# The last quad of the experts written out behind the loops, its last outputs in a PSUM bank of their own

## The edit

The loops of VectorE, ScalarE and GpSimd run over all quads but the last, and the last quad follows behind them as code of its own. In it nothing is split, copied or gathered for a quad to come, and TensorE's small product is gone. The last unit's second layer writes to a bank of its own, `ps_l`; ScalarE moves two of its four pieces and VectorE the other two. GpSimd copies the row index of the last quad ahead of its waits. The declarations of `quads_before`, `idx_l`, `ps_l` and `yb_moved` are left out here.

```diff
@@ GpSimd
-        n = count_of_quads(pool)
+        n = quads_before_last(pool)
         with pool.Fori(0, n) as j:
             pool.wait_ge(ring_ready, 4 * j + 8)
             keep_rows(j + 2, j + 3)
...
-        pool.wait_ge(scattered, 16 * n + 16)
+
+        nc.gpsimd.tensor_copy(idx_l[:], ids[:, bass.ds(n, 1)]).then_inc(idx_ready, 1)
+        landed = pool.alloc_register("landed")
+        pool.reg_mov(landed, n)
+        for _ in range(4):
+            pool.reg_add(landed, landed, landed)
+        copied()
+        pool.wait_ge(ey_used, n + 2)
+        pool.reg_add(landed, landed, 32)
+        pool.wait_ge(yb_moved, 1)
+        nc.gpsimd.indirect_dma_start(
+            out[:, :], bass.IndirectOffsetOnAxis(ap=idx_l[:, 0:1], axis=0), yv, None,
+            bounds_check=last_token, oob_is_err=False).then_inc(scattered, 16)
+        pool.wait_ge(scattered, landed)
         pool.wait_ge(x_in, 16 * n + 48)
@@ VectorE
         link(nc.vector.tensor_scalar(quads[:], quads[:], 2, None, ALU.logical_shift_right))
+        link(nc.vector.tensor_scalar(quads_before[:], quads[:], 1.0, None, ALU.subtract))
...
-        n = count_of_quads(dve)
-        with dve.Fori(0, n) as j:
+        n = quads_before_last(dve)
+
+        def quad(j, last):
+
             mine_j = xres[:, bass.ds(j, 1), :].rearrange("p o d -> p (o d)")
             for s in range(4):
                 dve.wait_ge(ey_done, 4 * j + s + 1)
-                turn_hidden(4 * j + s + 2)
-                if s == 0:
-                    dve.wait_ge(xk_ready, j + 2)
-                dve.wait_ge(xu_ready, 4 * j + s + 1)
-                split(s)
+                if not (last and s == 3):
+                    turn_hidden(4 * j + s + 2)
+                if not last:
+                    if s == 0:
+                        dve.wait_ge(xk_ready, j + 2)
+                    dve.wait_ge(xu_ready, 4 * j + s + 1)
+                    split(s)
...
+            if last:
+                for k in range(2, 4):
+                    moved = nc.vector.tensor_copy(yb[H2 * 3:P, DQ * k:DQ * (k + 1)], ps_l[H2 * k:H2 * (k + 1), 0:DQ])
+                moved.then_inc(yb_moved, 1)
             dve.wait_ge(ey_left, 4 * j + 5)
             dve.wait_ge(scattered, 16 * j + 16)
             dve.wait_ge(gate_step, 2 * j + 2)
+            if last:
+                dve.wait_ge(yb_moved, 1)
             nc.vector.scalar_tensor_tensor(
                 out=yv, in0=yb[:], scalar=gate[:, 0:1], in1=mine_j[:, 0:DM], op0=ALU.mult, op1=ALU.add)\
                 .then_inc(ey_used, 1)
+
+        with dve.Fori(0, n) as j:
+            quad(j, False)
+        quad(n, True)
@@ ScalarE
             for s in range(4):
                 u = 4 * j + s
-                act.wait_ge(h_done, u + 2)
-                take_rows(u + 2, (s + 2) % 4)
-                act.wait_ge(ht_ready, u + 1)
-                relu()
+                if not (last and s == 3):
+                    act.wait_ge(h_done, u + 2)
+                    if not (last and s == 2):
+                        take_rows(u + 2, (s + 2) % 4)
+                    act.wait_ge(ht_ready, u + 1)
+                    relu()
...
-                for k in range(4):
-                    last = nc.scalar.activation(yb[H2 * s:H2 * (s + 1), DQ * k:DQ * (k + 1)],
-                                                ps_y[H2 * k:H2 * (k + 1), 0:DQ], ACT.Copy)
-                last.then_inc(ey_left, 1)
+
+                at_end = last and s == 3
+                own_y = ps_l if at_end else ps_y
+                for k in range(2 if at_end else 4):
+                    moved = nc.scalar.activation(yb[H2 * s:H2 * (s + 1), DQ * k:DQ * (k + 1)],
+                                                 own_y[H2 * k:H2 * (k + 1), 0:DQ], ACT.Copy)
+                moved.then_inc(ey_left, 1)
+
+        with act.Fori(0, n) as j:
+            quad(j, False)
+        quad(n, True)
@@ TensorE
-            pe.wait_ge(h_act, end)
             if e + 1 < E:
+                pe.wait_ge(h_act, end)
                 pe.wait_ge(w_in_e[(e + 1) % WS], 32 * ((e + 1) // WS + 1))
                 pe.wait_ge(xu_ready, end + 1)
                 first_layer((e + 1) % WS)
+                pe.wait_ge(ht_ready, end)
+                pe.wait_ge(ey_left, end)
+                second_layer(ws, ps_y)
             else:
-                nc.tensor.matmul(ps_h[0:H2, 0:H2], xuT[:, 0:H2], ident[:, 0:H2], start=True, stop=True).then_inc(h_done, 1)
-            pe.wait_ge(ht_ready, end)
-            pe.wait_ge(ey_left, end)
-            second_layer(ws)
+                pe.wait_ge(ht_ready, end)
+                pe.wait_ge(ey_left, end)
+                second_layer(ws, ps_l)
```

More of the change, by code:

```diff
@@ L290, in program @@
     quads = sb("quads", [P, 1], I32)
+    quads_before = sb("quads_before", [P, 1], I32)
     left_out = sb("left_out", [P, E])
@@ L299, in program @@
     idx_s = sb("idx_s", [P, 1], I32)
+    idx_l = sb("idx_l", [P, 1], I32)
     xg = sb("xg", [P, XW])
@@ L320, in program @@
     ps_y = ps[:, 4]
+    ps_l = ps[:, 5]
     ps_x = ps[:, 7]
@@ L359, in program @@
     xu_ready = sem("xu_ready"); h_done = sem("h_done"); h_act = sem("h_act"); ht_ready = sem("ht_ready")
+    yb_moved = sem("yb_moved")
     ey_done = sem("ey_done"); ey_left = sem("ey_left"); ey_used = sem("ey_used"); scattered = sem("scattered")
@@ L401, in bound, with quads_before_last @@
         return eng.value_load(endi[0:1, e:e + 1], min_val=2 * (e + 1), max_val=MAXU)
-    def count_of_quads(eng):
-        return eng.value_load(quads[0:1, 0:1], min_val=E // 2, max_val=MAXQ)
+    def quads_before_last(eng):
+        return eng.value_load(quads_before[0:1, 0:1], min_val=E // 2 - 1, max_val=MAXQ - 1)
     block = ctx.enter_context(nc.Block())
@@ L960, in _, with quad @@
         act.wait_ge(bounds_ready, 1)
-        n = count_of_quads(act)
-        with act.Fori(0, n) as j:
+        n = quads_before_last(act)
+        def quad(j, last):
             for s in range(4):
                 u = 4 * j + s
-                act.wait_ge(h_done, u + 2)
-                take_rows(u + 2, (s + 2) % 4)
-                act.wait_ge(ht_ready, u + 1)
-                relu()
+                if not (last and s == 3):
[4 more added lines that the diff above has]
+                    relu()
                 if s == 2:
@@ L1222, in first_layer, with second_layer @@
             last.then_inc(h_done, 1)
-        def second_layer(ws):
+        def second_layer(ws, into):
             for f in range(FT):
                 for k in range(4):
-                    last = nc.tensor.matmul(ps_y[H2 * k:H2 * (k + 1), 0:DQ], hT[:, f * H2:(f + 1) * H2],
+                    last = nc.tensor.matmul(into[H2 * k:H2 * (k + 1), 0:DQ], hT[:, f * H2:(f + 1) * H2],
                                             w2[:, ws, f, k * DQ:(k + 1) * DQ], start=(f == 0), stop=(f == FT - 1))
@@ L1252, in _ @@
                 first_layer((e + 1) % WS)
-            else:
-                nc.tensor.matmul(ps_h[0:H2, 0:H2], xuT[:, 0:H2], ident[:, 0:H2], start=True, stop=True).then_inc(h_done, 1)
-            pe.wait_ge(ht_ready, end)
-            pe.wait_ge(ey_left, end)
-            second_layer(ws)
+                pe.wait_ge(ht_ready, end)
+                pe.wait_ge(ey_left, end)
+                second_layer(ws, ps_y)
+            else:
+                pe.wait_ge(ht_ready, end)
+                second_layer(ws, ps_l)
             start = end
```

## The program it belongs to

```python
def _moe2_ref(x, w_skip, w_gate, w1, w2):        # x is 3072 x 384, w1 8 x 384 x 1024, w2 8 x 1024 x 384
    do_compute = x @ w_skip > 0
    out = x.copy()
    xc = x[do_compute]
    logits = xc @ w_gate
    e_idx = np.argmax(logits, axis=1)
    probs = np.exp(logits - logits.max(-1, keepdims=True))
    probs /= probs.sum(-1, keepdims=True) + 1e-09
    gate_w = probs[np.arange(len(xc)), e_idx]
    y = np.zeros_like(xc)
    for e in range(8):
        mask = e_idx == e
        h = np.maximum(xc[mask] @ w1[e], 0.0)
        y[mask] = gate_w[mask, None] * (h @ w2[e])
    out[do_compute] = xc + y
    return out
```

## Where the time went without the edit

| what | value |
|---|---|
| time, median of 3 executions | 930.04 us (926.02 to 931.64) |
| time of the profiled execution | 928.17 us |
| span of the profiled execution | 926.4 us |
| mean granted TensorE clock | 0.994 of full speed |
| TensorE (matmul) busy | 888.9 us, 96% of the span |
| VectorE busy | 510.6 us, 55% |
| ScalarE busy | 222.1 us, 24% |
| GpSimd busy | 113.4 us, 12% |
| busy from 905.0 to 912.3 us | TensorE 6.03, VectorE 3.89, ScalarE 4.22, GpSimd 2.27 us |
| busy from 912.3 to 926.4 us | TensorE 0.00, VectorE 2.15, ScalarE 0.95, GpSimd 3.66 us |

### Its profile

The page is one execution under the profiler, slowest core; times in us unless marked ns, Lnnn a source line. Parts: engine busy times, 40 slices in busy tenths (PEclk is TensorE's granted clock), DMA queues, the critical chain, the costliest instruction groups (busy, mean ns, idle before and its releaser), DMA issues.

```text
span 926.4 us, 30457 instructions
## 1 busy us (share of the span) xinstructions
PE 888.9 (96%) x13544; PEld 586.2 (63%) x13544; DVE 510.6 (55%) x1286; ACT 222.1 (24%) x586; POOL 113.4 (12%) x151
## 2 busy tenths in 40 slices
PE   5989999999999999999999999999999989999993
PEld 4965666666566666656656665666555557777772
DVE  7968754868467847735762676222111326666563
ACT  3121211120121022112111311211011015655552
POOL 2010100011010110011000101000100132332333
PEclk9999999999999999999999999999999999999997
DMA  9930004002200410050006000000480012464411
GB/s 351 352 126 2 28 20 154 26 4 92 81 29 1 159 41 2 1 180 21 1 1 197 4 1 18 36 2 1 124 336 1 18 54 82 183 238 171 169 35 33
DMA packets 20639, 78.20 MB, mean 84 GB/s; under 512 B 3768, under 2 KB 11605, under 8 KB 17600
## 3 DMA queue, kind: packets, MB, share of 16 engines
q1 hardware_dynamic: 10896, 61.46, 18.2%
q10 hardware_dynamic: 6912, 9.55, 2.9%
q0 software_dynamic: 2736, 5.75, 2.1%
HBM read 64.69 MB, written 12.23 MB: 83 GB/s over the span
## 4 chain that ended last, share of the span: by engine, by line
PE 90%; DMA 4%; POOL 1%; DVE 1%; issue 1%; ACT 0%; SPq 0%; POOLq 0%; DVEq 0%; ACTq 0%
PE ps L1178 21%; PE ps L1165 21%; PE ps L1154 21%; PE ps L1220 6%; PE ps L1228 6%; PE ps L1003 3%; PE ps L1066 2%; DMA out<-sig,idx_s 2%; PE ps L1119 2%; DMA prod<-in_turned_moe_w_out 1%; PE ps L1080 1%; PE ps L1048 1%; PE ps L1036 1%; PE ps L1095 1%; PE ps L1108 1%
## 5 line engine op out<-in xcount | busy, mean ns | idle before, releaser
L1154 PE MATMUL ps<-xT,shared 128*128 128x384 f32 x576 | 203.9, 490 | 0.7 <-ACT xT L919 0.7
L1165 PE MATMUL ps<-xT,shared 128*128 128x384 f32 x576 | 204.5, 491 | 0.0
L1178 PE MATMUL ps<-wo,prod 128*128 128x393 f32 x576 | 199.8, 498 | 0.0
L736 DVE TENSOR_TENSOR prod<-sig,ps 128x384 f32<-128x384 f32 x96 | 53.2, 554 | 237.0 <-PE ps L1165 236.5
L1178 PEld LDWEIGHTS ps<-wo,prod 128*128 128x128 f32 x576 | 106.7, 190 | 74.4 <-issue 0.6
L1154 PEld LDWEIGHTS ps<-xT,shared 128*128 128x128 f32 x576 | 107.4, 190 | 72.1 <-issue 0.8
L1165 PEld LDWEIGHTS ps<-xT,shared 128*128 128x128 f32 x576 | 107.0, 190 | 70.2
L924 ACT ACTIVATE sig<-ps 128x384 f32<-128x384 f32 x96 | 47.1, 491 | 279.5 <-PE ps L1154 279.5
L1220 PE MATMUL ps<-arena,xuT 128*32 128x256 f32 x1248 | 78.7, 383 | 6.4 <-ACT xuT L951 3.4
L683 DVE TENSOR_TENSOR arena<-arena 128x30 f32<-128x30 f32 (+14 forms) x240 | 79.8, 332 | 8.2
L681 DVE TENSOR_TENSOR arena<-arena 128x30 f32<-128x30 f32 (+14 forms) x240 | 79.3, 330 | 6.4
(11 more groups left out here) (174 smaller groups left out, 704.5 us busy)
## 6 DMA issues: line engine op xcount, KB each, us to landing
arena<-in_moe_w SPq DMA_DIRECT2D x16, 1536.0 KB, 11.2
arena<-in_kq SPq DMA_DIRECT2D x7, 1536.0 KB, 9.5
x_scratch<-x ACTq DMA_DIRECT2D x24, 196.5 KB, 4.1
arena<-in_kn SPq DMA_DIRECT2D x8, 576.0 KB, 3.9
shared<-in_v SPq DMA_DIRECT2D x8, 576.0 KB, 11.2
arena<-in_kr SPq DMA_DIRECT2D x8, 576.0 KB, 5.3
out<-x ACTq DMA_DIRECT2D x24, 192.0 KB, 4.2
prod<-in_turned_moe_w_out SPq DMA_DIRECT2D x1, 2304.0 KB, 12.8
```

The source lines that it names most:

```text
L736: nc.vector.tensor_tensor(prod[:, f, :], sig[:, f % 2, :], ps_m[3 - f % 2][:, 0:CT], ALU.mult)\
L1154: last = nc.tensor.matmul(ps_m[f % 2][:, 0:CT], wg[:, a, f * P:(f + 1) * P], xT[:, a, :], start=(a == 0), stop=(a == KT - 1))
L1165: last = nc.tensor.matmul(ps_m[3 - f % 2][:, 0:CT], wv[:, a, f * P:(f + 1) * P], xT[:, a, :], start=(a == 0), stop=(a == KT - 1))
L1178: last = nc.tensor.matmul(ps_m[t][:, 0:XW], prod[:, a, t * P:(t + 1) * P], wo[:, a, :], start=(a == 0), stop=(a == NF - 1))
```

## Measured

The kernel needs nearly the same time, 0.45% less.

Over five executions of each kernel the changed one took 925.16 us (923.69 to 926.98) and the kernel before 930.04 us (926.02 to 931.64). The ratio is 0.9955, with a 95% interval of 0.9937 to 0.9973: about 4.9 us less by the medians, a small gain that is clear of the noise. The profiled executions took 923.69 us after (span 921.8 us) and 928.17 us before (span 926.4 us), and the spans differ by 4.6 us.

A forecast was written before the change was run, and what follows sets the result against it. TensorE paces the 32-row units until its last second layer, then a serial chain runs to the end. Multiply-add 1.05 us earlier plus 3.2 to 3.8 us off the scatter's wait: 4.2 to 4.8 us less, 925.5 us (921.5 to 929.5).

The forecast's parts named there:

- The change leaves TensorE's end where it is: End of TensorE's work: unmoved, since the last second layer still waits for ScalarE to empty the previous unit's bank (1.20 us idle).
- The multiply-add begins 0.69 us behind the last matmul: Last quad on VectorE: with the moves shared by ScalarE and VectorE, the multiply-add begins near 912.95, 1.05 us earlier.
- The scatter starts 0.3 to 0.9 us behind the multiply-add: Last scatter on GpSimd: waits for the multiply-add alone, removing 3.2 to 3.8 us of the 4.07 us between them.
- Landing and exit stay: After the last scatter's start: its own 1.05 us, the landing and the exit are unchanged.
- The scatter before must have landed by the time of the multiply-add: Scatter issued at 907.49 must land by 912.95; the 3.0 us median fits, the longest, 8.1 us, would give back 2.6 us.
- The way to the other side: Written-out last quad: instruction-loading stalls, three of 3 us less the gain ending at 934.5 us; slower by over 1%: 0.05.

## Review

### Why the prediction was right

The change made the kernel 4.9 us faster by the medians (925.16 against 930.04 us, ratio 0.9955, 95% interval 0.9937 to 0.9973). The main cause is that GpSimd no longer copies and gathers rows for a quad that nobody uses between the last multiply-add and the last scatter. That way took 4.07 us before and 0.83 us after. With GpSimd's part of the change alone (its loop one quad shorter, and a last scatter behind it whose index is copied ahead) the stretch from the last matmul to the end of the span fell from 14.14 to 10.84 us, and the kernel took 926.27 us where the kernel before took 929.56 us beside it. With these copies and the gather put back into the changed kernel the same stretch grew from 10.04 to 13.11 us, and the kernel took 927.8 us beside the same 929.56 us.

The prediction was 925.5 us, from a sum of 4.2 to 4.8 us less; the two profiled spans differ by 4.6 us. One of its steps missed and one term was mis-sized; both were small, and they had opposite signs.

- **"The change leaves TensorE's end where it is": this failed.** The prediction held that the last second layer still waits until ScalarE has emptied the bank of the unit before. The diff printed in front of it shows such a wait for `ey_left` in the last branch, but that line is an error of the printed diff; the measured kernel writes to its own bank and waits for the hidden values alone. Its last second layer started 0.50 us behind the start of the last turn of hidden values instead of 1.05 us. With that one wait put back, in one execution, it was 1.05 us again, with 1.20 us of waiting for ScalarE, and the stretch behind the last matmul was as long as with the whole change (9.98 against 10.04 us). So the wait that was dropped gave 0.55 us that the prediction didn't count, and it is all that the bank of its own brought.
- **The multiply-add begins 0.69 us behind the last matmul: mis-sized, it was 0.90.** The moves were sized well (0.49 us for two on ScalarE, 0.53 for two on VectorE against an estimate of 0.54). What was left out is the handing over: VectorE's sequencer needed 0.34 us for four small instructions, waits and an address, between the moves and the multiply-add. Against the 1.75 us of before this step brings 0.85 us instead of 1.05. With all four moves on ScalarE the multiply-add started 1.34 us behind the last matmul, so sharing the moves between two engines is worth 0.44 us of the 0.85. The rest, 0.41 us, is put down to the turn of hidden values and the ring transposes that VectorE no longer does for nobody: before, they kept it busy until 913.99 us, past the end of ScalarE's moves at 913.29. That part is a difference of the other two figures and wasn't tried alone.
- **The scatter starts 0.3 to 0.9 us behind the multiply-add: right, at the slow end, 0.83 us.** The removed 3.24 us lie within the 3.2 to 3.8 us of the prediction and carry the result. What remains is no longer dead work: 0.76 us pass between GpSimd's last register instruction and the start of the scatter. The lower bound of 0.3 us came from the way from a VectorE result to a copy on GpSimd, and the scatter took longer than that to start; the upper one, the scatter's own 0.89 us behind an index copy, was near.
- **Landing and exit stay: right.** From the scatter's start to the end of the span it was 7.70 us before and 7.69 us after, and the transfer landed 2.6 us after its issue. The Trainium skill, Perfetto Trace Analysis, section "DMA Instruction — SWDGE (GPSIMD)", says that the profile's end of such an instruction is the end of descriptor making, not of the transfer. The trace agrees: the row ran from 914.11 to 915.12 us, in which the DMA engines moved nothing (share 0.00); from 915.12 to 916.70 us they moved 118 GB/s, and in the 5.1 us from there to the end of the span nothing again.
- **The scatter before must have landed by the time of the multiply-add: it had.** Issued at 907.54 us, it landed 2.6 us later and held nothing up: the multiply-add's wait at 912.66 ended with VectorE's own move.
- **The way to the other side, that an engine stalls to load the code behind its loop: it didn't happen.** From the multiply-add of the quad before, in the loop, to the turn of the last hidden values, in the code written out, it was 6.84 us after and 6.85 us before, and the page counts 81 packets of instruction loading in both. Two of the four dead splits of VectorE (its ring transposes at 904.29 and 907.28 us) lay in that stretch before, and taking them out brought nothing there: TensorE still had units to do.

So the gain lies at the end, and is about half a per cent: 4.1 us of it behind the last matmul, where TensorE has no work left that hides another engine's, and 0.55 us in the wait in front of the last second layer. That the prediction came within 0.4 us owes something to luck: 0.55 us that it missed and 0.20 us that it overrated stand against a scatter that came at the slow end of its bounds, and single executions of one kernel differ by more than 3 us. That the two profiled spans show nothing but the legs' 4.65 us is luck too: the changed kernel was 1.14 us ahead at the end of the dense stage and lost that again at the first expert, at a lower clock (see below).

### What to carry to other kernels

In a loop that runs ahead of its consumer, the last rounds do work for rounds that never come. While the limiting engine was busy this cost nothing here, but behind its last instruction what stood ahead of the last store in GpSimd's order was paid almost in full (4.44 us of work, 3.24 us of gain, since 0.83 us pass before the scatter anyhow and 0.37 us ran beside the multiply-add). So find the last store, and ask of every instruction in front of it on its engine whether the store needs it. A bank of its own for the last result takes out one more wait, if the wait is dropped with it: without the wait the last second layer started 0.55 us sooner, with it not at all.

### What the runs showed of the hardware

**VectorE and GpSimd slow each other down.** In these traces it was the one that started second that took longer. With GpSimd's copies put back between the last move and the last scatter, the first copy (128 x 393) started 0.11 us ahead of the multiply-add (128 x 384, two tensor inputs in SBUF) and took 0.52 us; the multiply-add took 0.82 us, against 0.62 us with GpSimd idle; and the second copy (128 x 384), which started beside it, 0.84 us. In the kernel before, the multiply-add started first and kept its 0.62 us; the first copy, 0.25 us behind it, took 0.75 us, and the second, alone, 0.50 us. Where the multiply-add of that kernel came only behind both copies, at 845.77 us, the first copy took 0.52 us too (from 844.49 us). And in the changed kernel, at 868.88 us, one multiply-add started 0.04 us behind a second copy, which kept its 0.51 us, and took the longest of all, 0.88 us. The Trainium skill, GPSIMD Engine Reference, section "1. Specifications", lists GpSimd's SBUF interfaces as shared with VectorE, with contention for instructions with two SBUF inputs. The traces agree, and the cost falls on either engine: 0.20 us on the multiply-add at the end of the kernel with the copies put back, 0.26 us on the one at 868.88 us, 0.23 and 0.34 us on copies.

**The granted TensorE clock behind the dense stage differs between executions.** In all six profiles TensorE is idle for 3.1 to 3.7 us before the first expert's first layer. In the profile of before the granted clock stayed at 1.00 (2.4 GHz) from 757 to 770 us and that layer's 24 matmuls took 1.54 us on the chain of waits. In the five other profiles the mean granted clock of that stretch was 0.87; in the changed kernel it was 0.50 (1.2 GHz) for part of it, and the layer took 1.96 us in the changed kernel and 2.70 to 2.82 us in the four kernels with one part of the change set differently. The length of the idle stretch doesn't put them in order: the kernel before kept the clock through 3.35 us, and one of the others lost it with 3.10 us. Windows of the changed kernel, after one of the kernel before (stretch in us, length, busy us and instructions of TensorE, its weight loads, VectorE, ScalarE and GpSimd, clock, DMA share, GB/s):

```profile
757.00:770.00 13.00, 8.99 (x232) 5.91 (x234) 7.47 (x26) 4.00 (x15) 4.33 (x8) 1.00 0.16 42
```

```profile
759.00:761.00 2.00, 1.35 (x24) 0.85 (x24) 1.27 (x5) 0.28 (x1) 1.02 (x1) 0.89 0.00 0
761.00:763.00 2.00, 1.35 (x16) 0.40 (x12) 0.73 (x3) 0.56 (x2) 0.00 (x0) 0.50 0.40 101
...
757.00:770.00 13.00, 9.70 (x228) 6.02 (x231) 7.22 (x26) 4.01 (x15) 4.33 (x8) 0.87 0.13 32
```

The changed kernel left the dense stage 1.14 us earlier than the kernel before (750.72 against 751.86 us) and had lost that lead by the end of the second of its first layers (764.58 against 764.47 us), which is why the two traces stand level when the change begins to act. Whether the fall has anything to do with the change can't be said from one profile of before, and the interval of the ratio (2.5 to 5.9 us) is too wide to tell. The Trainium skill, TensorE: Matmul & The Clock Gate, section "Part 1: The HAM clock gate", says that the array runs at half its clock until activity releases the throttle; the 0.50 and 1.00 levels agree with it.

**The start of an indirect transfer.** From GpSimd's last register instruction to the start of the last scatter it was 0.76 us in each of the four kernels in which GpSimd does nothing else there: the changed one, the one with GpSimd's part of the change alone, the one with TensorE's wait put back and the one with all four moves on ScalarE. What makes up this time wasn't tried, and stays open.
